# Attention, routed experts and an MLP on one core: two normalisations in an attention step, and the order of the experts' first products

### What does this kernel compute?

```python
scores = scale * np.matmul(q, k.transpose(0, 1, 3, 2))           # q, k, v: (4, 8, 576, 64)
thresh = np.max(scores, axis=-1, keepdims=True) - tau
scores = np.where(scores >= thresh, scores, -1000000000.0)
attn = np.exp(scores - np.max(scores, axis=-1, keepdims=True))
attn = attn / (np.sum(attn, axis=-1, keepdims=True) + 1e-09)
x = np.matmul(attn, v)                                           # heads side by side: (4, 576, 512)
logits = x @ w_gate                                              # 8 experts
...                                                              # e: argmax of the token, or the token before's expert
p = softmax(logits)
x = p[e] * (np.maximum(x @ w1[e], 0.0) @ w2[e])                  # w1: (8, 512, 1024), w2: (8, 1024, 512)
xn = (x - mu) / np.sqrt(var + 1e-06) * g_ln
out = x + np.maximum(xn @ w_ch1, 0.0) @ w_ch2                    # w_ch1: (512, 2048), w_ch2: (2048, 512)
```

### What was edited?

In the steps of attention in which VectorE has a low part to subtract (1, 3 and 5) ScalarE now normalises before the exponential instead of after it; in steps 6 and 8 it stays behind. In the experts' first product the two halves are no longer done one after the other: for each chunk and each of the three terms, the product for half 0 is followed by that for half 1, with the same stationary block of rows, so that the two banks alternate. Both banks' relus of the tile before are waited for at the start, and both halves end with the last two products. The number of products is the same.

```diff
@@ first_product
                 for half in range(2):
                     ge(pe, m_relu[half], t)
-                    for c in range(KC):
-                        a = c * FE + half * BANK
-                        mm = product(scores[:, 0, half, :], xT[par][:, 0, c, :], xT[par][:, 1, c, :],
-                                     w_hl[:, slot, 0, a:a + BANK], w_hl[:, slot, 1, a:a + BANK], c == 0, c == KC - 1)
-                    mm.then_inc(m_h, 1)
+                for c in range(KC):
+                    for x, (rows, weights) in enumerate(((0, 0), (0, 1), (1, 0))):
+                        for half in range(2):
+                            a = c * FE + half * BANK
+                            mm = pe.matmul(scores[:, 0, half, :], xT[par][:, rows, c, :], w_hl[:, slot, weights, a:a + BANK],
+                                           start=(c == 0 and x == 0), stop=(c == KC - 1 and x == 2))
+                            if c == KC - 1 and x == 2:
+                                mm.then_inc(m_h, 1)
@@ step, on ScalarE
+                    ended = (has_prev if i < 2 else has_tiles) and role((i - 2) % NT)[3]
+                    low_step = has_prep and i - 1 in SLOT.values()
+                    if ended and low_step:
+                        normalise(*back(hp, i, par, 2))
                     if has_tiles and i < NT - 1:
                         exp_tile(hp, i + 1, par)
                     elif has_prep and i == NT - 1:
                         exp_tile(hp + 1, 0, 1 - par)
-                    if (has_prev if i < 2 else has_tiles) and role((i - 2) % NT)[3]:
+                    if ended and not low_step:
                         normalise(*back(hp, i, par, 2))
```

### Where does the old version spend its time?

How to read it: one execution, slowest core, us unless ns; L and a number is a source line. 1 busy time by engine, 2 the same in 40 slices (tenths; PEclk the granted TensorE clock), 3 DMA queues, 4 the chain that set the end, 5 groups by cost and what they waited for, 6 DMA issues and landing times.

```text
span 1148.1 us, 20283 instructions
## 1 busy us (share of the span) xinstructions
PE 1094.5 (95%) x6658; PEld 987.0 (86%) x6659; DVE 519.1 (45%) x1188; ACT 407.2 (35%) x821; POOL 362.8 (32%) x413
## 2 busy tenths in 40 slices
PE   6999999999999769999999999999999999999996
PEld 5899999999999648888888888898989989898995
DVE  6878888788787652232232233440312213031110
ACT  5767776777777601111111112420201102021110
POOL 1233333211111066698689992201101010010000
PEclk9999999999999869999999999999999999999999
DMA  8222332223225058745536634100101010010000
GB/s 232 65 54 61 74 74 53 53 73 75 63 53 179 22 165 314 226 158 198 183 115 221 231 99 148 45 3 21 35 19 38 10 46 0 18 37 9 19 1 28
DMA packets 104065, 100.88 MB, mean 88 GB/s; under 512 B 65056, under 2 KB 74272, under 8 KB 103520
## 3 DMA queue, kind: packets, MB, share of 16 engines
q1 hardware_dynamic: 91040, 71.54, 20.5%
q0 software_dynamic: 4880, 16.00, 4.5%
q10 hardware_dynamic: 8112, 12.89, 3.6%
HBM read 73.95 MB, written 22.03 MB: 84 GB/s over the span
## 4 chain that ended last, share of the span: by engine, by line
PE 66%; issue 22%; POOL 6%; DVE 2%; POOLq 1%; ACT 0%; DVEq 0%
PE scores L963 6%; PE scores L965 6%; PE scores L964 6%; PE scores L877 4%; PE scores L879 4%; PE ptr L877 4%; PE scores L878 4%; PE ptr L879 4%; PE ptr L878 4%; PE bankx L877 3%; PE pvo L877 3%; PE bankx L879 3%; PE pvo L879 3%; PE pvo L878 3%; PE bankx L878 3%
## 5 line engine op out<-in xcount | busy, mean ns | idle before, releaser
L724 PE MATMUL pvo<-v_raw,pT 128*128 128x64 f32 (+1 forms) x1152 | 149.9, 273 | 14.4 <-ACT x_pair L1024 12.5
L724 PEld LDWEIGHTS pvo<-v_raw,pT 128*128 128x128 f32 x1152 | 139.8, 191 | 25.9 <-issue 24.6
L1171 ACT ACTIVATE hTc<-scores 128x384 fp32r<-128x384 f32 x96 | 46.8, 492 | 253.3 <-PE scores L965 248.2
L1208 DVE SCALAR_TENSOR_TENSOR p_two<-scores,thr,e_sb 128x576 f32<-128x576 f32 x128 | 104.6, 817 | 69.9 <-ACT e_sb L1000 69.0
L1000 ACT ACTIVATE e_sb<-scores,negm 128x576 f32<-128x576 f32 x144 | 107.0, 743 | 69.0 <-DVE negm L1199 67.3
L664 POOL DMA_INDIRECT out<-xm x18 | 17.7, 984 | 356.4 <-DVE xm L1503 356.4
L963 PE MATMUL scores<-xnT,w_hl 128*128 128x384 f32 x384 | 129.2, 336 | 0.0
L964 PE MATMUL scores<-xnT,w_hl 128*128 128x384 f32 x384 | 129.1, 336 | 0.0
L965 PE MATMUL scores<-xnT,w_hl 128*128 128x384 f32 x384 | 129.1, 336 | 0.0
L594 POOL TENSOR_TENSOR w_hl<-w_raw,w_hl 128x4096 fp32r<-128x4096 f32 x14 | 126.7, 9052 | 1.1
L514 POOL TENSOR_TENSOR thr<-neg_tau,negm 128x1 f32<-128x1 f32 x144 | 27.6, 192 | 295.9 <-DVE negm L1199 295.9
(11 more groups left out here) (228 smaller groups left out, 2220.3 us busy)
## 6 DMA issues: line engine op xcount, KB each, us to landing
w_raw<-in_moe_w SPq DMA_DIRECT2D x16, 2048.0 KB, 9.2
w_raw<-in_moe_w_ch SPq DMA_DIRECT2D x4, 2048.0 KB, 9.0
y_sorted<-y_sb ACTq DMA_DIRECT2D x25, 256.5 KB, 3.5
x_sorted<-ring SPq DMA_DIRECT2D x23, 256.0 KB, 5.7
xg<-x_sorted ACTq DMA_DIRECT2D x23, 256.0 KB, 6.1
q1T<-q1T SPq DMA_DIRECT2D x30, 144.0 KB, 2.4
q_raw<-in_q SPq DMA_DIRECT2D x32, 128.0 KB, 2.4
v_raw<-in_v SPq DMA_DIRECT2D x32, 128.0 KB, 2.4
```

The costliest lines, as they stand in the source:

```text
L724: mm = pe.matmul(out, pT[:, (par + i) % 2, c, :], v_raw[:, par, c, heads, :].rearrange("p h d -> p (h d)"), start=(c == 0 and i == unit[0] ...
L1208: dve.scalar_tensor_tensor(p_of(i).rearrange("p (a c) -> p a c", **two), scores[:, (par + i) % 2, :, 0:HALF], thr[:, m:m + 1], e_sb[:, (pa ...
```

### How long did it take before?

| what | value |
|---|---|
| median of 3 runs | 1150.46 us |
| profiled execution | 1149.84 us, span 1148.1 us |
| TensorE products (PE) | 1094.5 us busy, 95% |
| TensorE weight loads (PEld) | 987.0 us, 86% |
| VectorE (DVE) | 519.1 us, 45% |
| ScalarE (ACT) | 407.2 us, 35% |
| attention, 150 to 350 us | per 100 us: PE 96.4, DVE 80.3, ACT 72.8 |
| experts, 500 to 700 us | per 100 us: PE 100.0, DVE 28.3, ACT 18.5 |

### What was expected?

Attention was taken as bound by the loop of VectorE's mask and maxima and ScalarE's exponential, not TensorE. Later exponentials losing about 2.5 to 3.5 us, with nothing saved in the experts, gave 1153 us, range 1147 to 1157.

### Faster or slower?

Run time went up by 0.81%.

The changed kernel takes 1157.91 us (median of nine runs, 1154.47 to 1165.49), against 1149.76 us before (nine runs, 1149.16 to 1152.14): the ratio is 1.0081, with a 95% interval of 1.0058 to 1.0103. The changed kernel is slower by about 8 us, and its runs lie 11 us apart where those of before lie within 3 us.

A forecast was written before the change was run, and what follows sets the result against it.

The forecast's parts named there:

- The step that failed: Attention: VectorE's mask and maxima with ScalarE's exponential set the pace; removing most of TensorE's 12.5 us of waits gains nearly nothing.
- The term it did work out: Attention, steps 1, 3 and 5 of 8 odd pairs: later exponentials delay the next mask, about 2.5 to 3.5 us lost.
- The experts' products: Experts' first products: alternating banks saves nothing, as number of products and loads stays; first tile's relu may cost 0.1 us.
- The strongest case for the other side: Experts: alternating banks saves 10 ns on each of 600 first products, no attention loss, 1144.5 us; faster by over 0.2%: 0.17.

### Why was the prediction wrong?

Attention goes through each pair of heads in nine steps, one for each tile of query rows; step 7 also has the gate products, ten short products for the routing. The main cause: the earlier normalisation in step 5 moved a wait of TensorE from step 6 into step 7, to just ahead of the gate products, and there its granted clock fell from 1.00 to 0.50, that is from 2.4 to 1.2 GHz, six times within attention in the profiled execution. With step 5 alone put back the kernel took 1151.83 us instead of 1157.91; with step 7's wait filled by repeated transposes it took 1152.18. In the profiled executions of both the clock stayed at 1.00 throughout attention.

- **Slower was right, the size was not.** The forecast was 1153 us, 1147 to 1157; measured were 1157.91 us. The step that failed: TensorE does not set the pace in attention, so moving its waits costs nothing. That holds only while its clock is full: then VectorE's maxima wait 1.5 us for scores in the whole kernel. At the lower clock TensorE's work no longer fits into a step, and the others wait for it: the maxima 6.7 us in all, 0.49 us already at the first tile after the fall, and ScalarE's copies 24.1 us for transposes instead of 18.3. The pair of heads from 62.23 to 89.43 us, with the clock low for some 7 us of it, took 27.20 us; the same pair took 24.26 us before. The prediction does not mention the clock, which the trace of before showed at 1.00 throughout attention. Slower was forecast for the later exponentials, which make about 1.7 of the 8 us; the larger part has a cause that the prediction does not have.
- **The term it did work out was right in kind and too large.** It put down 2.5 to 3.5 us for exponentials that come later than VectorE's low part, from three steps in each of eight odd pairs of heads. At full clock an odd pair takes 23.26 us from mask to mask instead of 23.03. This comes from steps 1 and 3 only (0.05 and 0.17 us), and only seven odd pairs have low parts: 7 x 0.23 = 1.6 us. The two kernels whose clock stayed full agree with it: they are 1.7 and 2.0 us above the 1150.14 us of the kernel before timed beside them.
- **What is left is the clock.** Of the 8.2 us between the medians about 1.7 are the later exponentials, so about 6.5 go with the falls of the clock; the two kernels without falls were 6.1 and 5.7 us faster than the changed one. In the profiled execution, one of the slower ones, attention ends 15.1 us later, of which 13.5 are left after those 1.6; the clock was low for about 31 us of it, worked out from the granted clock of stretches of 1 us. With the earlier normalisations alone, attention ended 9.2 us later (last mask at 395.75 us) with the clock low for about 17 us, which leaves 7.6 us: in both, about 0.44 us lost for each microsecond at the lower clock. The other runs agree: over the nine of the changed kernel the mean granted clock and the time go together, from 0.983 at 1154.47 us through 0.980 at 1157.23 to 1157.91 us to 0.972 at 1165.49 us, while 27 runs of the kernel before stay at 0.984 to 0.987.
- **The experts' products were right.** Alternating two banks, with a stationary block used for two products in a row, took 1150.61 us by itself, a ratio of 1.0003 (0.9994 to 1.0013). The MLP's rows of before had shown one half of it: the second product in a row on one stationary block took 336 ns like the first. They have no alternating banks, so the other half was open until this run. The strongest case for the other side, some nanoseconds off each product, did not come about.
- **TensorE's busy share does not show the loss.** The slower kernel shows TensorE at 96% instead of 95%: at half the clock the same product counts as busy for longer (0.59 us instead of 0.38). The Trainium skill, page "Trainium Kernel Development and Optimization", section "Performance Expectations", calls matmul busy time a bad metric for how close a kernel is to the roofline, because matmuls are pipelined. This trace agrees that the share misleads, with the larger one in the slower kernel, and adds the clock as a second reason.
- **Why just there.** Before the change TensorE waited as well, up to 0.70 us at a time, in step 6 ahead of the products of tile 4 with the values, with 3.6 us of other products in between before the gate products began; its clock stayed full. After it, the 0.54 us stand only one group of products, about 1 us, ahead of the ten gate products. All six falls follow that sequence; eight of the 14 such waits are followed by no fall. That closeness to the gate products is what counts is inferred from this and from the two runs that undid it; a run with the gate products moved elsewhere was not tried, and why a fall follows some of the waits stays open. With the earlier normalisations alone the profiled execution had four falls, all of them in pairs of heads where the changed kernel has one too. The Trainium skill, page "TensorE: Matmul & The Clock Gate", section "A second HAM failure mode: psum-queue depth-cycling", tells of a kernel in which short idle spells of TensorE between groups of products make its clock swing between the two levels. The trace agrees in part: six waits of 0.54 or 0.55 us were followed by a fall, while waits of 0.70 us one step earlier were not.

### What carries over to other kernels?

Slack on an engine that does not set the pace was not free to move here, because the engine was TensorE: a wait that ended up just ahead of short products cost it half its clock for microseconds at a time, and then it did set the pace. After any change to when TensorE waits, read the granted clock by stretches before anything else, and take a widened scatter of the run times as a sign of it (11 us against 3 here). A wait that is removed where no path depends on it can turn up again somewhere else, as it did here in the next step; see first where it will stand next.

### What did the runs show of the hardware?

The granted clock fell with no single recorded wait of TensorE longer than 0.55 us nearby, in a stage where TensorE shows 97% busy (349.79 of 360 us from 30 to 390 us; 1.83 of 2.00 us just ahead of the first fall). A larger single wait, 0.70 us, one step earlier left it at 1.00 in every pair of heads when only the normalisation of step 5 was put back. And 0.9 us more TensorE work per pair, which filled the wait, made the kernel about 6 us faster than without it.
